# A two-layer network after a Fourier filter: which engine splits the second layer's weights, when, and where they are kept

## The edit

The high part of the eighth pair of the first layer and of all pairs of the second is made by two copies on GpSimd instead of one cast on ScalarE. The eighth pair no longer waits for unit 3. The pairs of the second layer are made two to a super-tile in super-tiles two to five of the first layer: one after GpSimd's operand sums, one after its operand subtractions. Each goes to a buffer of its own in SBUF (`w_out`) and from there to DRAM (`w1_parts`); in the last super-tile both parts are loaded over the old pair once its last product is done.

```diff
+        w1_parts = nc.dram_tensor("w1_parts", (PAIRS, 2, P, WCOL), F32, kind="Internal").ap()
+        w_out = sbuf(ctx, "w_out", [P, 2, WCOL], F32R)
+        def next_weights(s):
+            return (2 * s - 2, 2 * s - 1) if 1 <= s <= PAIRS // 2 else ()
...
 # sync
                 if s:
                     store_out(s - 1, 0)
                     store_out(s - 1, 1)
+                for p in next_weights(s):
+                    load_w(PAIRS + p)
+                for p in next_weights(s):
+                    sp.wait_ge(w_hi_done, PAIRS + p + 1)
+                    sp.dma_start(w1_parts[p, 0], f32(w_out[:, 0, :])).then_inc(w1_hi_stored, 16)
+                    sp.wait_ge(w_lo_done, PAIRS + p + 1)
+                    sp.dma_start(w1_parts[p, 1], f32(w_out[:, 1, :])).then_inc(w1_lo_stored, 16)
                 if s == NS - 1:
+                    sp.wait_ge(w1_hi_stored, 16 * PAIRS)
+                    sp.wait_ge(w1_lo_stored, 16 * PAIRS)
                     for p in range(PAIRS):
-                        load_w(PAIRS + p)
+                        sp.wait_ge(d12_done, (NS - 1) * PAIRS + p + 1)
+                        sp.dma_start(f32(w_hi[p][:]), w1_parts[p, 0]).then_inc(w1_loaded[p], 16)
+                        sp.dma_start(f32(w_lo[p][:]), w1_parts[p, 1]).then_inc(w1_loaded[p], 16)
...
 # tensor
-                    if s % NS == 0:
-                        pe.wait_ge(w_hi_done, s // NS * PAIRS + p + 1)
-                        pe.wait_ge(w_lo_done, s // NS * PAIRS + p + 1)
+                    if s == 0:
+                        pe.wait_ge(w_hi_done, p + 1)
+                        pe.wait_ge(w_lo_done, p + 1)
+                    if s == NS:
+                        pe.wait_ge(w1_loaded[p], 32)
...
 # scalar
-                if u == LATE_UNIT:
-                    weight_hi(LATE_PAIR)
-                k = u - 2 - (NS - 1) * PAIRS
-                if 0 <= k < PAIRS:
-                    weight_hi(PAIRS + k)
...
 # gpsimd
             def weight_lo(k):
-                p = k % PAIRS
+                hi, lo = (w_hi[k], w_lo[k]) if k < PAIRS else (w_out[:, 0], w_out[:, 1])
+                half = WCOL // 2
+                if k >= LATE_PAIR:
+                    pool.wait_ge(w_sum, 4 * (k + 1))
+                    if k > PAIRS:
+                        pool.wait_ge(w1_hi_stored, 16 * (k - PAIRS))
+                        pool.wait_ge(w1_lo_stored, 16 * (k - PAIRS))
+                    pool.tensor_copy(hi[:, 0:half], w_raw[:, k % 2, P:P + half]).then_inc(w_half, 1)
+                    pool.tensor_copy(hi[:, half:], w_raw[:, k % 2, P + half:]).then_inc(w_hi_done, 1)
+                    pool.wait_ge(w_half, k - LATE_PAIR + 1)
                 pool.wait_ge(w_hi_done, k + 1)
...
-                if s != NS - 1:
-                    for piece in range(NOP if s + 1 < 2 * NS else 0):
-                        operand_lo(s + 1, piece)
-                else:
-                    for k in range(PAIRS):
-                        weight_sums(PAIRS + k)
-                        if 1 <= k <= NOP:
-                            operand_lo(s + 1, k - 1)
-                        weight_lo(PAIRS + k)
+                later = next_weights(s)
+                if later:
+                    weight_sums(PAIRS + later[0])
+                    weight_lo(PAIRS + later[0])
+                for piece in range(NOP if s + 1 < 2 * NS else 0):
+                    operand_lo(s + 1, piece)
+                if later:
+                    weight_sums(PAIRS + later[1])
+                    weight_lo(PAIRS + later[1])
```

More of the change, by code:

```diff
@@ L55 @@
 LATE_PAIR = PAIRS - 1
-LATE_UNIT = 3
 def group_of(i):
@@ L215, in build @@
         w_sum, w_hi_done, w_lo_done = sem("w_sum"), sem("w_hi_done"), sem("w_lo_done")
+        w_half = sem("w_half")
+        w1_hi_stored, w1_lo_stored = sem("w1_hi_stored"), sem("w1_lo_stored")
+        w1_loaded = [sem(f"w1_loaded{p}") for p in range(PAIRS)]
         xr_loaded, t_sum = sem("xr_loaded"), sem("t_sum")
@@ L601, in weight_hi @@
             def weight_hi(k):
-                p = k % PAIRS
-                if k >= PAIRS:
-                    act.wait_ge(d12_done, (NS - 1) * PAIRS + p + 1)
                 act.wait_ge(w_sum, 4 * (k + 1))
-                act.copy(w_hi[p][:], w_raw[:, k % 2, P:12 * P]).then_inc(w_hi_done, 1)
+                act.copy(w_hi[k][:], w_raw[:, k % 2, P:12 * P]).then_inc(w_hi_done, 1)
             def operand_hi(s, piece):
@@ L849, in weight_lo @@
             def weight_lo(k):
-                p = k % PAIRS
-                pool.wait_ge(w_hi_done, k + 1)
[L852 to L856, removed]
+                hi, lo = (w_hi[k], w_lo[k]) if k < PAIRS else (w_out[:, 0], w_out[:, 1])
[8 more added lines that the diff above has]
+                    pool.wait_ge(w_half, k - LATE_PAIR + 1)
+                pool.wait_ge(w_hi_done, k + 1)
+                pool.tensor_tensor(lo[:, 0:half], w_raw[:, k % 2, P:P + half],
+                                   f32(hi[:, 0:half]), ALU.subtract)
+                pool.tensor_tensor(lo[:, half:], w_raw[:, k % 2, P + half:],
+                                   f32(hi[:, half:]), ALU.subtract).then_inc(w_lo_done, 1)
             def operand_sums(s):
```

## The computation

```python
def _attn_ref(x, filt_r, filt_i):            # x: 2 x 3008 x 256
    X = np.fft.rfft(x, axis=1)
    F = (filt_r + 1j * filt_i)[None, :, :]
    return np.fft.irfft(X * F, n=x.shape[1], axis=1)
x = attn_out.reshape(6016, 256)
h = x @ w_in1                                # 256 x 2048
x = np.where(h > 0, h, np.exp(np.minimum(h, 0)) - 1) @ w_out1     # 2048 x 256
h = x @ w_in2
y = (h * np.clip(h + 3, 0, 6) / 6) @ w_out2
```

## Baseline

| | before |
|---|---|
| median of 3 executions | 1104.79 us |
| profiled execution, its time | 1103.63 us |
| profiled execution, its span | 1101.8 us |
| TensorE busy | 1093.9 us (99%) |
| weight loads of TensorE busy | 882.8 us (80%) |
| VectorE busy | 757.3 us (69%) |
| ScalarE busy | 765.9 us (70%) |
| GpSimd busy | 280.4 us (25%) |
| DMA, all | 54.20 MB, mean 49 GB/s |
| granted TensorE clock | 0.999 |

### Its profile

One profiled execution on the slowest core, in us unless ns is written; L12 is line 12 of the kernel. 1 busy time (PEld: TensorE's weight loads), 2 busy tenths in 40 slices (PEclk: granted clock), 3 DMA queues, 4 the chain that ended last, 5 costly groups with the idle time before them and its releaser, 6 DMA issues.

```text
span 1101.8 us, 13377 instructions
## 1 busy us (share of the span) xinstructions
PE 1093.9 (99%) x4798; PEld 882.8 (80%) x4798; DVE 757.3 (69%) x941; ACT 765.9 (70%) x1149; POOL 280.4 (25%) x215
## 2 busy tenths in 40 slices
PE   9999999999999999999999999999999999999998
PEld 4666878888888888888887888888888888888886
DVE  7998676666666676676687866665665666666665
ACT  0554788788788788888898666566666666666654
POOL 4757051111111111120398620120121021020000
PEclk9999999999999999999999999999999999999999
DMA  9755200200100101101211201001101001000001
GB/s 288 241 173 175 91 1 3 74 1 14 63 1 31 44 1 38 39 1 38 76 58 57 76 1 38 38 1 38 38 1 38 38 1 38 38 1 1 38 1 38
DMA packets 29330, 54.20 MB, mean 49 GB/s; under 512 B 3408, under 2 KB 19664, under 8 KB 29264
## 3 DMA queue, kind: packets, MB, share of 16 engines
q1 hardware_dynamic: 23648, 44.12, 12.0%
q10 hardware_dynamic: 5616, 9.22, 2.5%
HBM read 34.83 MB, written 18.51 MB: 48 GB/s over the span
## 4 chain that ended last, share of the span: by engine, by line
PE 91%; ACT 4%; DVE 2%; issue 1%; POOL 1%; ACTq 0%; POOLq 0%
PE ps L479 43%; PE ps L470 13%; PE ps L468 13%; PE ps L469 13%; PE ps L432 3%; PE ps L400 3%; PE ps L408 2%; DVE e L776 2%; PE ps L417 1%; ACT e L634 1%; ACT w_hi L606 1%; ACT e L636 1%; PE ps L419 1%; PE ps L420 1%; PE ps L438 0%
## 5 line engine op out<-in xcount | busy, mean ns | idle before, releaser
L790 DVE TENSOR_TENSOR g_lo<-e,g_hi 128x502 fp32r<-128x502 f32 (+1 forms) x288 | 276.5, 988 | 135.0 <-ACT g_hi L669 134.3
L468 PE MATMUL ps<-op_hi,w_hi 128*128 128x502 f32 x672 | 261.9, 390 | 0.0
L470 PE MATMUL ps<-op_lo,w_hi 128*128 128x502 f32 x672 | 261.8, 390 | 0.0
L469 PE MATMUL ps<-op_hi,w_lo 128*128 128x502 f32 x672 | 261.2, 389 | 0.0
L479 PE MATMUL ps<-g_lo,w_hi 128*128 128x502 f32 x766 | 236.9, 390 | 1.2 <-DVE g_lo L790 0.9
L479 PE MATMUL ps<-g_hi,w_hi 128*128 128x502 f32 x766 | 235.7, 389 | 0.2 <-ACT g_hi L669 0.2
L479 PE MATMUL ps<-g_hi,w_lo 128*128 128x502 f32 x766 | 234.9, 388 | 0.0
L873 POOL TENSOR_TENSOR op_lo<-op_raw,op_hi 128x1004 fp32r<-128x1004 f32 (+1 forms) x48 | 100.8, 2102 | 448.3 <-ACT op_hi L614 448.1
L479 PEld LDWEIGHTS ps<-g_lo,w_hi 128*128 128x128 f32 x766 | 143.3, 188 | 32.4 <-DVE g_lo L790 3.9
L479 PEld LDWEIGHTS ps<-g_hi,w_hi 128*128 128x128 f32 x766 | 143.7, 188 | 29.9 <-ACT g_hi L669 1.2
L479 PEld LDWEIGHTS ps<-g_hi,w_lo 128*128 128x128 f32 x766 | 144.1, 188 | 29.3
(11 more groups left out here) (74 smaller groups left out, 1147.9 us busy)
## 6 DMA issues: line engine op xcount, KB each, us to landing
op_raw<-y SPq DMA_DIRECT2D x36, 251.0 KB, 3.6
x_ring<-x_dev SPq DMA_DIRECT2D x32, 192.0 KB, 4.9
y<-ystage SPq DMA_DIRECT2D x12, 502.0 KB, 2.9
out_dev<-ystage SPq DMA_DIRECT2D x11, 502.0 KB, 2.9
y<-ystage ACTq DMA_DIRECT2D x18, 235.0 KB, 2.5
f_ring<-f_dev SPq DMA_DIRECT2D x11, 384.0 KB, 6.6
w_raw<-w_dev ACTq DMA_DIRECT2D x16, 256.0 KB, 4.5
w_raw<-w_dev SPq DMA_DIRECT2D x16, 256.0 KB, 3.1
```

What stands on the lines that cost most here:

```text
L468: pe.matmul(out, w_hi[p][:, cols], hi, start=start, stop=False, skip_group_check=True)
L469: pe.matmul(out, w_lo[p][:, cols], hi, start=False, stop=False, skip_group_check=True)
L470: pe.matmul(out, w_hi[p][:, cols], lo, start=False, stop=True, skip_group_check=True).then_inc(done, 1)
L790: return dve.tensor_tensor(g_lo[:, tiles, :], e[:, tiles, :], f32(g_hi[:, tiles, :]), ALU.subtract)
```

## Measured

Change in run time: -0.34%.

The kernel after takes 1100.70 us (median of 6 executions, 1100.19 to 1101.14), against 1104.73 us before (6 executions, 1104.62 to 1105.99): a ratio of 0.9966, with a 95% interval of 0.9956 to 0.9976. It is faster by 4.0 us by the medians, 0.34% by the ratio. Beside another set of executions of before it took 1100.62 us against 1105.05, ratio 0.9963 (0.9949 to 0.9976).

The account below looks back on a forecast made before the run. TensorE was taken as the bound, busy in all 80 us of a steady stretch. 1104.8 - 3.7 (two losses) + 0.3 + 0.8 = 1102.2 us, likeliest 1102.0 us; range 1100.6 to 1104.6 us.

Parts of the forecast that it names:

- The first loss: In 120 to 200 us, starting at the eighth pair: about 10 matmuls missing on TensorE, 2.3 us, expected to go.
- The 0.2 us that the forecast added: Units before the 120 to 200 us window: a little of the eighth pair's delay, taking 1102.2 to 1102.0 us.
- 0.3 us for GpSimd working beside VectorE at the end of the filter: At the end of the transform: some 0.3 us returned because GpSimd now works beside VectorE.
- The change of layers: In 540 to 620 us: 6 matmuls missing while GpSimd and ScalarE are busier, 1.4 us, expected to go.
- The splits in super-tiles two to five: GpSimd splits two pairs per super-tile, stretching VectorE's low part; 0.1 us for each of eight pairs, 0.8 us paid.
- The strongest way to the slower side: Half of VectorE's 1.5 us stretch reaches TensorE at eight pairs, 6.0 us, giving 1107.1 us; slower by over 0.2%: 0.11.
- an estimate of at most 3.4 us: Copies added to GpSimd's splits in super-tiles two to five: at most 3.4 us a pair, its two subtractions' time.

## Review

### Why the prediction was right, and where its sizes and one mechanism were off

The forecast was 1102.0 us, faster by 2.8 us, in a range of 1100.6 to 1104.6. Measured: 1100.70 us against 1104.73, faster by 4.0 us (ratio 0.9966, 0.9956 to 0.9976). The direction and the two places of the gain held. The traces show three parts of the outcome; with the length of a unit read from one ScalarE copy in each, their sizes are -1.95, -1.6 and +1.0 us, together -2.5 us. The other 1.5 us of the medians' gain stand in neither profiled execution.

**The first loss: the eighth pair, made late.** The forecast priced this at 2.3 us, from about ten missing matmuls. Measured: the first super-tile fell from 84.78 to 82.83 us, 1.95 us. With only this part of the change made, it fell to 82.85 us and the kernel took 1102.66 us, 1.8 us under its before. That the lateness is the main cause was shown by leaving the cast on ScalarE and moving it from unit 3 to unit 0: units 3 and 4 went from 11.12 and 12.12 us to 10.22. Done by GpSimd at the end of the filter the cast cost nothing; on ScalarE in unit 0 it lengthened that unit by 0.8 us.

The way by which the lateness reached TensorE was told in part only. The forecast had ScalarE idle 2.17 us for sums that came late. That wait ends at 157.76 us, but TensorE's largest wait, 0.88 us of the 1.95, ends at 155.37 us: it was for a low part on VectorE that took 3.80 us instead of 1.79 beside GpSimd's late work. So a good part of this loss is the same hold between GpSimd and VectorE that the forecast counted only as a cost of the change.

The 0.2 us that the forecast added for a delay of the pair in units before the window was not there: units 0 to 2 took 31.80 us before and 31.78 after.

**0.3 us for GpSimd working beside VectorE at the end of the filter.** This did not occur. The first unit took 12.13 us against 12.12, and the filter's last pieces on VectorE took 0.65 us each in both traces.

**The change of layers.** The forecast said 1.4 us from six missing matmuls in 540 to 620 us. Measured: super-tiles 6 and 7 held 1.6 us of delay before (164.85 us, against 163.25 with no weights made and no delay carried in) and none after. With ScalarE's casts there cut to a tenth, and GpSimd as busy as ever, the delay was gone (163.27 us), so it needs the casts on an engine that is already full; whether it also needs GpSimd beside them was not tried, and with shorter casts GpSimd's subtractions start earlier too. The delay is not the same in every execution. With the eighth pair alone changed, and nothing there, the same two super-tiles took 165.73 us: GpSimd's subtraction went ahead of VectorE's, the next low part took 3.81 us, and TensorE lost another 0.73 us. With the eighth pair's cast moved to unit 0, GpSimd went ahead too, but the next low part took 2.87 us and the two super-tiles 164.90 us. So one of the three profiled executions with this code lost 0.9 us more than the forecast could read.

**The splits in super-tiles two to five.** The forecast put 0.1 us on each of eight pairs, 0.8 us. Measured: these super-tiles took 327.94 us instead of 326.51, and 0.43 us of that came back at the start of the sixth (162.82 against 163.25), so 1.0 us; in a second execution 0.75. With GpSimd's sums, copies and subtractions left out for seven pairs and all transfers kept, they took 326.50 us: the price is GpSimd's work against VectorE's, not the 23 MB of extra traffic. That slack would take most of it was right: a low part stretched from 1.79 to 4.57 us cost TensorE a few tenths. The strongest way to the slower side, half of each stretch reaching TensorE, did not happen; its time of 1107.1 us left out the forecast's own 0.3 us and should have read 1107.4.

**The size that missed** is the total: the terms add up to 2.6 us and the forecast to 2.8, where the medians give 4.0. The sum took losses read from one profiled execution off a median of 1104.8 us. That execution took 1103.63 us, 1.1 us less than its own median. The traces give 2.5 us for the change, close to the terms of the sum; that they come so close is partly luck, as the errors of the terms cancel: 2.3 us for 1.95, 1.4 for 1.6, 0.3 for nothing and 0.8 for 1.0. What the slower executions of before lose, and the profiled one does not, stays open. The 0.9 us at the change of layers could be a part of it, but no slower execution of the kernel before was profiled, and two of three executions with that code did without this loss. The start of the network also differs from one profiled execution to another, from 110.4 to 113.7 us over all kernels here, which widens every comparison of medians. With the second layer's part alone the kernel took 1.4 us less than before, with an interval of about 0.3 to 2.3 us, while its one profiled execution had a network 0.3 us longer than before; this stays the less certain half.

The main cause, outright: TensorE was the bound, and the change took away two delays that reached it, 1.95 us from a late cast with GpSimd's subtractions and operand sums queued behind it and 1.6 us from casts on a full ScalarE at the change of layers, and paid back about 1.0 us by holding VectorE in four earlier super-tiles. That is 2.5 us of the measured 4.0; the rest is not placed.

### What to carry to other kernels

A wait of an in-order engine costs through what is queued behind it: the eighth pair of weights was needed only in unit 7, yet GpSimd waiting for it from 105 to 147 us delayed the sums that ScalarE needed in unit 4, and put its subtractions and sums beside VectorE in units 3 and 4. Preparation work did best where the engines beside it still had idle time in every unit; there a stretch of 2.8 us cost the bound engine a few tenths. And before a loss of one or two microseconds is read from a trace, its execution's own time should be compared with the median, and the missing matmuls counted, since busy time showed 80.00 us of 80 where one or two matmuls were missing.

### What the runs showed of the hardware

GpSimd and VectorE hold each other for whole instructions. Where their recorded starts lie 20 ns apart, either may go first: VectorE's subtraction took 0.67 us in one execution and 2.23 in two, GpSimd's 2.26 in the first and 1.71 in the others. With VectorE second, super-tiles 6 and 7 were 0.9 us longer where its next low part took 3.81 us, and as in the first execution where it took 2.87 us. VectorE's operations with one input in PSUM kept their 0.67 us while GpSimd worked, and those with two inputs in SBUF did not. These are rows picked from the kernel before with ScalarE's casts at the change of layers cut to 128 of 1408 columns:

```profile
560.50 2.67 POOL L856 TENSOR_TENSOR w_lo<-w_raw,w_hi 128x704 fp32r<-128x704 f32 x1
561.52 0.67 DVE L777 SCALAR_TENSOR_TENSOR e<-e,ps 128x502 f32<-128x502 f32 x1
...
566.34 2.37 POOL L874 TENSOR_TENSOR op_lo<-op_raw,op_hi 128x1004 fp32r<-128x1004 f32 x1
567.22 2.03 DVE L791 TENSOR_TENSOR g_lo<-e,g_hi 128x502 fp32r<-128x502 f32 x1
```

The Trainium skill (SBUF — State Buffer, "SBUF: two separate sides") names operations with two SBUF inputs, beside those in a 2-port perf mode, as those of VectorE that take the shared pair; the rows of VectorE agree.

A copy of 128x704 on GpSimd took 0.77 us and a subtraction of that size 1.69 us, so the high part of a pair costs GpSimd 1.5 us where nothing is in its way; ScalarE needed 1.37 us for the whole. In the running network the second copy of most pairs took 1.75 us (median of eight), 2.5 us for both, against an estimate of at most 3.4 us in the forecast.
